# Dense layer: in-place split of x with two high buffers over four chunks, copy-out inside chunk 1, late weight pieces every second chunk

### Which function is being tuned?

```python
q, k, v: (4, 8, 576, 64)                       # attention
x = out_up + out_local                         # -> (2304, 512)
# the stage that the change acts in
h = x @ w_in                                   # (2304, 512) @ (512, 2048)
g = h * np.cos(h)
x2 = g @ w_out                                 # (2304, 2048) @ (2048, 512)
# experts
expert_idx = argmax(x2 @ w_gate)               # 8 experts, 512 -> 1024 -> 512
out[mask] = gate_w * (maximum(x2[mask] @ w1[e], 0) @ w2[e])
```

### Which lines change?

`x_lo` now lies over `xT` itself: the low part overwrites x in place for all tokens, and the room goes to a second `x_hi`. The split of the next block's x is done one quarter at a time inside chunks 3, 5, 7 and 9. `chunk` is cut into two functions on each engine, and the other work is put between the halves: the split of x, the copy of the accumulators (in chunk 1), and the late weight pieces, now in chunks 0, 2, ..., 10 of block 0. The loops over blocks take two blocks per turn. The first expert's weights are loaded in another order, as they share memory with `xT`.

```diff
+SPLIT_AT = (3, 5, 7, 9)
+        x_lo = nc.alloc_sbuf_tensor_at("x_lo", [P, KC, N], F32R, offset=base + 128 * KIB)
-        x_hi = place("x_hi", [P, KC, BT], F32R)
-        x_lo = place("x_lo", [P, KC, BT], F32R)
+        x_hi = [place(f"x_hi{i}", [P, KC, BT], F32R) for i in range(2)]
...
# sync: first expert's pieces
-            sp.wait_ge(xs_lo, KC * BLOCKS)
-                for n in range(4):
-                    ... load piece n
+                sp.wait_ge(xs_lo, KC * BLOCKS)
+                sp.wait_ge(h_done, FC * (BLOCKS - 1))
+                for n in (0, 3, 5, 7):
+                    load(n)
+                sp.wait_ge(h_done, FC * BLOCKS)
+                for n in (1, 2):
+                    load(n)
                 store_x2(BLOCKS - 1)
-                for n in range(4, PIECES_E):
-                    ... load piece n
+                for n in (4, 6):
+                    load(n)
...
# scalar
-            def split_x(j, k):
-                if k == 0:
-                    at_least(act, h_done, FC * j)
-                act.activation(x_hi[:, k, :], xT[:, k, bass.ds(j * BT, BT)], ACT.Copy).then_inc(xs_hi, 1)
+            def split_x(j, par, k):
+                at_least(act, h_done, FC * (j - 1))
+                act.activation(x_hi[par][:, k, :], xT[:, k, bass.ds(j * BT, BT)], ACT.Copy).then_inc(xs_hi, 1)
-            def ff_block(j, last):
+            def ff_block(j, par, last):
                 for f in range(FC):
-                    if f == FC - 1 and not last:
-                        for k in range(KC):
-                            split_x(j + 1, k)
-                    chunk(FC * j + f, f % 2)
+                    n = FC * j + f
+                    chunk_turns(n, f % 2)
                     if f == 1 and not (isinstance(j, int) and j == 0):
                         evacuate(j - 1)
-                    if isinstance(j, int) and j == 0 and f < PIECES_FF - PIECES_EARLY:
-                        split_ff(PIECES_EARLY + f)
-                        if PIECES_EARLY + f + 1 < PIECES_FF:
-                            load_piece(PIECES_EARLY + f + 1)
+                    if f in SPLIT_AT and not last:
+                        split_x(j + 1, 1 - par, SPLIT_AT.index(f))
+                    if isinstance(j, int) and j == 0 and f % 2 == 0 and f // 2 < PIECES_FF - PIECES_EARLY:
+                        split_ff(PIECES_EARLY + f // 2)
+                    chunk_cos(n, f % 2)
+                    if isinstance(j, int) and j == 0 and f % 2 == 0 and PIECES_EARLY + f // 2 + 1 < PIECES_FF:
+                        load_piece(PIECES_EARLY + f // 2 + 1)
...
# vector
-                dve.tensor_tensor(x_lo[:, k, :], xT[:, k, bass.ds(j * BT, BT)], f32(x_hi[:, k, :]),
-                                  ALU.subtract).then_inc(xs_lo, 1)
+                cut = bass.ds(j * BT, BT)
+                dve.tensor_tensor(x_lo[:, k, cut], xT[:, k, cut], f32(x_hi[par][:, k, :]), ALU.subtract).then_inc(xs_lo, 1)
-                    if f == FC - 1 and not last:
-                        for k in range(KC):
-                            split_x(j + 1, k)
-                    chunk(FC * j + f, f % 2)
+                    n = FC * j + f
+                    chunk_angle(n, f % 2)
+                    if f in SPLIT_AT and not last:
+                        split_x(j + 1, 1 - par, SPLIT_AT.index(f))
+                    if isinstance(j, int) and j == 0 and f % 2 == 0 and f // 2 < PIECES_FF - PIECES_EARLY:
+                        split_ff(PIECES_EARLY + f // 2)
+                    chunk_times(n, f % 2)
                     if 3 <= f < 3 + TT and not (isinstance(j, int) and j == 0):
                         x2T_copy(TT * (j - 1) + f - 3)
-                    if isinstance(j, int) and j == 0 and f < PIECES_FF - PIECES_EARLY:
-                        split_ff(PIECES_EARLY + f)
...
# scalar, vector and tensor alike
-            with act.Fori(1, BLOCKS - 1) as j:
-                ff_block(j, False)
+            with act.Fori(0, BLOCKS // 2 - 1) as jj:
+                ff_block(2 * jj + 1, 1, False)
+                ff_block(2 * jj + 2, 0, False)
```

More of the change, by code:

```diff
@@ L451, in load_expert, with load @@
                     sp.dma_start(dst, src).then_inc(rawe_in[n], 16)
-            sp.wait_ge(xs_lo, KC * BLOCKS)
             def expert_zero_and_last_rows():
-                for n in range(4):
-                    src = moe2_w1[0, n * P:(n + 1) * P, :]
-                    sp.dma_start(raw_e[:, n, :], src).then_inc(rawe_in[n], 16)
-                store_x2(BLOCKS - 1)
-                for n in range(4, PIECES_E):
[L461 to L464, removed]
+                def load(n):
+                    if n < KC:
+                        sp.dma_start(raw_e[:, n, :], moe2_w1[0, n * P:(n + 1) * P, :]).then_inc(rawe_in[n], 16)
+                    else:
+                        c = 2 * (n - KC)
+                        sp.dma_start(raw_e[:, n, :].rearrange("p (c n) -> p c n", c=2),
+                                     moe2_w2[0, c * P:(c + 2) * P, :].rearrange("(c p) n -> p c n", c=2))\
+                            .then_inc(rawe_in[n], 16)
+                sp.wait_ge(xs_lo, KC * BLOCKS)
[5 more added lines that the diff above has]
+                    load(n)
+                store_x2(BLOCKS - 1)
+                for n in (4, 6):
+                    load(n)
             expert_zero_and_last_rows()
@@ L711, in _, with chunk_turns @@
                 if PAIR_ALL - KC <= i < PAIR_ALL:
-                    split_x(0, i - PAIR_ALL + KC)
-            def chunk(n, r):
+                    split_x(0, 0, i - PAIR_ALL + KC)
+            def chunk_turns(n, r):
                 act.wait_ge(h_done, n + 1)
@@ L720, in chunk, with chunk_cos @@
                     .then_inc(turns_done, 1)
+            def chunk_cos(n, r):
                 act.wait_ge(angle_done, n + 1)
@@ L737, in _ @@
             act.wait_ge(x_out, 2 * B * PAIRS)
-            def ff_block(j, last):
+            def ff_block(j, par, last):
                 for f in range(FC):
-                    if f == FC - 1 and not last:
-                        for k in range(KC):
-                            split_x(j + 1, k)
-                    chunk(FC * j + f, f % 2)
+                    n = FC * j + f
+                    chunk_turns(n, f % 2)
                     if f == 1 and not (isinstance(j, int) and j == 0):
                         evacuate(j - 1)
-                    if isinstance(j, int) and j == 0 and f < PIECES_FF - PIECES_EARLY:
-                        split_ff(PIECES_EARLY + f)
-                        if PIECES_EARLY + f + 1 < PIECES_FF:
-                            load_piece(PIECES_EARLY + f + 1)
-            ff_block(0, False)
-            with act.Fori(1, BLOCKS - 1) as j:
-                ff_block(j, False)
-            ff_block(BLOCKS - 1, True)
+                    if f in SPLIT_AT and not last:
[5 more added lines that the diff above has]
+                        load_piece(PIECES_EARLY + f // 2 + 1)
+            ff_block(0, 0, False)
+            with act.Fori(0, BLOCKS // 2 - 1) as jj:
+                ff_block(2 * jj + 1, 1, False)
+                ff_block(2 * jj + 2, 0, False)
+            ff_block(BLOCKS - 1, 1, True)
             evacuate(BLOCKS - 1)
@@ L897, in _, with chunk_angle @@
                 if PAIR_ALL - KC <= i < PAIR_ALL:
-                    split_x(0, i - PAIR_ALL + KC)
-            def chunk(n, r):
+                    split_x(0, 0, i - PAIR_ALL + KC)
+            def chunk_angle(n, r):
                 h = ps_h[r][:, 0:BT]
@@ L910, in chunk, with chunk_times @@
                                          in1=angle[r][:, :], op0=ALU.mult, op1=ALU.add).then_inc(angle_done, 1)
+            def chunk_times(n, r):
                 dve.wait_ge(cos_done, n + 1)
-                dve.tensor_tensor(turns[r][:, :], angle[r][:, :], h, ALU.mult).then_inc(g_done, 1)
+                dve.tensor_tensor(turns[r][:, :], angle[r][:, :], ps_h[r][:, 0:BT], ALU.mult).then_inc(g_done, 1)
             def x2T_copy(t):
@@ L916, in x2T_copy, with ff_block @@
                 dve.tensor_copy(x2T[:, :, :], ps_x2T[:, :].rearrange("p (c n) -> p c n", c=KC)).then_inc(x2T_out, 1)
-            def ff_block(j, last):
+            def ff_block(j, par, last):
                 for f in range(FC):
-                    if f == FC - 1 and not last:
-                        for k in range(KC):
-                            split_x(j + 1, k)
-                    chunk(FC * j + f, f % 2)
+                    n = FC * j + f
[5 more added lines that the diff above has]
+                    chunk_times(n, f % 2)
                     if 3 <= f < 3 + TT and not (isinstance(j, int) and j == 0):
                         x2T_copy(TT * (j - 1) + f - 3)
-                    if isinstance(j, int) and j == 0 and f < PIECES_FF - PIECES_EARLY:
-                        split_ff(PIECES_EARLY + f)
[L928 to L931, removed]
+            ff_block(0, 0, False)
+            with dve.Fori(0, BLOCKS // 2 - 1) as jj:
```

(28 more changed lines are left out.)

### What did one profiled run look like?

One profiled execution on the slowest core, in us unless ns is written; L12 is line 12 of the kernel. 1 busy time (PEld: TensorE's weight loads), 2 busy tenths in 40 slices (PEclk: granted clock), 3 DMA queues, 4 the chain that ended last, 5 costly groups with the idle time before them and its releaser, 6 DMA issues.

```text
span 934.6 us, 16363 instructions
## 1 busy us (share of the span) xinstructions
PE 834.2 (89%) x5833; PEld 709.8 (76%) x5834; DVE 546.9 (59%) x835; ACT 400.1 (43%) x686; POOL 336.8 (36%) x440
## 2 busy tenths in 40 slices
PE   3868877899999999999999999934999999999996
PEld 2657656678899799798799889723888888888884
DVE  1999885666556656656656646564634625526521
ACT  3777664434334424423423433340543524525521
POOL 4998883443333333333323323301122212221221
PEclk9898897999999999999999999965999999999999
DMA  9899870200000000000000030036625526336111
GB/s 179 182 216 210 171 137 23 80 20 1 34 1 1 34 0 0 34 0 0 12 22 0 0 124 1 1 124 202 214 68 195 171 81 218 111 136 220 39 39 35
DMA packets 89020, 77.96 MB, mean 83 GB/s; under 512 B 64014, under 2 KB 68622, under 8 KB 88976
## 3 DMA queue, kind: packets, MB, share of 16 engines
q1 hardware_dynamic: 81968, 57.97, 23.4%
q0 software_dynamic: 3680, 11.02, 3.5%
q10 hardware_dynamic: 3328, 8.39, 2.8%
HBM read 67.91 MB, written 10.49 MB: 84 GB/s over the span
## 4 chain that ended last, share of the span: by engine, by line
PE 69%; DVE 18%; ACT 6%; issue 3%; DMA 1%; SPq 1%; POOL 1%; DVEq 0%; ACTq 0%; POOLq 0%
PE psum L1194 17%; PE psum L1208 17%; PE psum L1288 13%; PE psum L1305 13%; DVE angle L909 2%; PE psum L1297 2%; PE psum L1223 2%; DVE angle L906 1%; DVE turns L904 1%; ACT angle L722 1%; DVE probs L843 1%; DVE sum_l L847 1%; DVE max_l L840 1%; PE psum L1276 1%; ACT probs L657 1%
## 5 line engine op out<-in xcount | busy, mean ns | idle before, releaser
L1194 PE MATMUL psum<-x_hi,w_in 128*128 128x384 f32 x768 | 218.4, 345 | 10.2 <-DVE turns L912 9.0
L1208 PE MATMUL psum<-w_out,g_hi 128*128 128x512 f32 x576 | 182.0, 397 | 9.4 <-ACT x L734 6.4
L722 ACT ACTIVATE angle<-angle 128x384 f32<-128x384 f32 x96 | 50.4, 525 | 257.0 <-DVE angle L909 257.0
L565 POOL TENSOR_SCALAR g_hi<-turns 128x384 fp32r<-128x384 f32 x96 | 53.5, 558 | 289.4 <-DVE turns L912 287.0
L1194 PEld LDWEIGHTS psum<-x_hi,w_in 128*128 128x128 f32 x768 | 142.1, 189 | 20.0 <-DVE turns L912 14.2
L1194 PE MATMUL psum<-x_lo,w_in 128*128 128x384 f32 x384 | 130.5, 340 | 0.0
L1208 PEld LDWEIGHTS psum<-w_out,g_hi 128*128 128x128 f32 x576 | 106.4, 188 | 30.7 <-ACT x L734 6.1
L912 DVE TENSOR_TENSOR turns<-angle,psum 128x384 f32<-128x384 f32 x96 | 53.2, 555 | 120.4 <-ACT angle L724 120.4
L1288 PE MATMUL psum<-w,xg_hi 128*128 128x512 f32 x352 | 113.8, 405 | 1.4 <-DVE xg_lo L1028 1.4
L1305 PE MATMUL psum<-w,hT_hi 128*128 128x512 f32 x352 | 114.0, 405 | 0.0
L1208 PE MATMUL psum<-w_out,g_lo 128*128 128x512 f32 x288 | 113.8, 395 | 0.0
(11 more groups left out here) (153 smaller groups left out, 1250.5 us busy)
## 6 DMA issues: line engine op xcount, KB each, us to landing
raw_e<-in_moe_w_dram SPq DMA_DIRECT2D x64, 512.0 KB, 5.8
q_nat<-in_q_dram SPq DMA_DIRECT2D x32, 144.0 KB, 4.5
k_nat<-in_k_dram SPq DMA_DIRECT2D x32, 144.0 KB, 4.6
v_grp<-in_v_dram SPq DMA_DIRECT2D x16, 288.0 KB
x_rows<-x SPq DMA_DIRECT2D x18, 256.0 KB, 2.1
v_win<-in_v_dram SPq DMA_DIRECT2D x64, 70.0 KB
raw<-in_moe_w_in_dram ACTq DMA_DIRECT2D x8, 512.0 KB, 5.4
raw<-in_moe_w_out_dram ACTq DMA_DIRECT2D x8, 512.0 KB, 3.6
```

Source lines behind the costliest of these rows:

```text
L565: pool.tensor_scalar(g_hi[r][:, :], turns[r][:, :], 1.0, 1.0, ALU.mult, ALU.mult).then_inc(ghi_done, 1)
L722: act.activation(angle[r][:, :], angle[r][:, :], ACT.Abs).then_inc(act_step, 1)
L1194: ins = pe.matmul(ps_h[r][:, 0:BT], w_in[:, a, k, cut], x[:, k, :], start=k == 0 and a == 0 and x is x_hi, stop=k == KC - 1 and a == 1)
L1208: ins = pe.matmul(ps_acc[t][:, :], g[r][:, cut], w_out[:, f, a, :], start=f == 0 and g is g_hi and a == 0, stop=f == FC - 1 and g is g_lo)
```

### What were the times without the change?

| | before |
|---|---|
| median of 3 runs | 937.94 us (934.33 to 939.65) |
| the profiled execution's own time | 936.4 us |
| its span | 934.6 us |
| TensorE matmul busy | 834.2 us, 89% of the span |
| VectorE, ScalarE, GpSimd busy | 59%, 43%, 36% |
| chain that ended last | TensorE 69%, VectorE 18%, ScalarE 6% |
| mean granted TensorE clock | 0.957 of full speed |

### What happened to the run time?

Faster: a run takes 2.2% less time than it did.

| | before | after |
|---|---|---|
| median | 936.13 us (933.75 to 939.65, 4 runs) | 915.66 us (912.45 to 918.28, 4 runs) |
| ratio | | 0.9776, 95% interval 0.9752 to 0.9800 |
| span of the profiled execution | 934.6 us | 914.7 us |
| TensorE, VectorE, ScalarE on the chain that ended last | 69%, 18%, 6% | 82%, 11%, 2% |
| mean granted TensorE clock | 0.957 | 0.949 |

What follows compares the result with a forecast made beforehand. TensorE was taken to set the dense layer's time as long as g comes in time. Boundaries 12.4 plus block 0 9.4, less 2 held back, gave about 20 us saved: 918 us, 8 in 10 between 912 and 925.

Steps and rivals of the forecast that it cites:

- block 0: Dense layer's first block, chunks 2 to 15: 64.1 us instead of 54.7, so 9.4 us lost to six weight pieces behind six chunks.
- the boundaries: Between dense-layer blocks: TensorE starves, losing about 1.4 us at the first and 2.75 us at each other four, 12.4 us recoverable.
- the 1 us held back for the fuller loop: Dense-layer loop: 1 us subtracted from the expected gain for small delays from the inserted work.
- burst and then copy-out: At block boundaries: four x splits on ScalarE and VectorE before chunk 15, then copy-out behind chunk 1, cause the loss.
- 1 held back for a gap filled wholly: Block 0: 1 us of the 9.4 left unclaimed because a weight piece fills VectorE's gap wholly.
- The other side: ScalarE and VectorE's cosine loop: inserted work stretches about 80 chunks from 4.21 to 4.5 us, 941 us; slower by over 0.5%: 0.02.

### Why was the prediction right?

Forecast: 918 us, 912 to 925. Measured: 915.66 us. The main cause of the gain is that the old order is gone, in which ScalarE and VectorE did side work (splits of x, late weight pieces, the copy-out) one after the other with the cosine steps, while each of them stood idle for the other inside every chunk. Their loop then ran late or slower than TensorE's 4.2 us a chunk (5.73 us with a weight piece behind it), and TensorE waited for g and for its accumulators. With the side work in the gaps TensorE is busy for 71.10 of 71.10 us in a block. Putting the split burst and the copy-out back together took the kernel to 927.66 us, putting the weight pieces back to 922.19 us.

The sum came out closer than its terms. Forecast were 19.8 us, and the traced spans differ by 19.9; but block 0 gave 2.0 us less than forecast, and this was made up by 0.5 us more at the boundaries, by the 1 us held back for the fuller loop and by some 0.6 us outside the counted parts, mostly a shorter gather of rows for the experts. That the errors cancelled is luck; the mechanism is not.

**Block boundaries, forecast 12.4 us, traced 12.9.** Blocks came from 74.0 to 71.13 us, four times, and the first boundary gave about 1.5. The reading of the cause was right too, burst and then copy-out, and the runs sharpened it. With only the burst back, blocks were 71.9 us apart; with only the copy-out back, 71.5; with both back, 73.6. The burst makes the loop late by less than TensorE has in hand, and only a late loop makes the copy-out behind chunk 1 keep TensorE waiting (6.5 us over five boundaries with both back, as before the change). With a second `x_hi` buffer, either part of the change alone would have saved most of the loss.

**Block 0, forecast 8.4 us (9.4 lost, less 1 held back for a gap filled wholly), traced 6.4.** The mechanism is shown: with the six pieces back behind chunks 0 to 5 the kernel took 922.19 us, its block 0 6.4 us longer. With them behind every second chunk it took 923.22 us, and between the halves of each of chunks 0 to 5 917.40 us. It is mainly the place that counts. The size was off because the prediction took TensorE at full clock from 163.7 us on. In the trace after, the granted clock is 0.50 (1.2 GHz) from 163.5 to 169.8 us, behind a wait of 2.6 us for g, and one group of hidden matmuls and most of an accumulate ran at half rate: 4.2 and 3.1 us instead of 2.1 each, 3.1 us more in all. The trace before has a wait of 3.05 us at the same place and full clock behind it. Had this trace had it too, the estimate is 6.4 + 3.1 = 9.5 us, so the full 9.4 us that block 0 had lost, and the 1 us held back for a filled gap wasn't needed. Other traces bear this out. With only the burst back block 0 took 87.7 us, and with only the copy-out back 87.1; the clock averaged 0.72 over 6 us behind the fill in both, which costs 1.7 us, and with that and the 0.75 and 0.36 us of a boundary taken off (the first boundary counted like the others) about 85 us are left, as 88.1 - 3.1 gives. With the pieces behind each of chunks 0 to 5 TensorE had time to spare, and the half clock cost nothing: block 0 took 94.5 us with an average of 0.72 over 6.1 us, and as much at full clock in the kernel before, its first boundary's 1.5 us taken off.

**The 1 us held back for a fuller loop** was not needed either. No wait of TensorE is left at the boundaries.

**The other side**, a loop stretched to 4.5 us in 80 chunks, did not come. The loop of ScalarE and VectorE takes 3.95 us where nothing is put in and TensorE doesn't hold it up, and 3.92 us in a chunk of the changed kernel with a weight piece between the halves (sine steps at 176.04 and 179.96 us). With a piece behind the chunk it takes 5.74 us.

The Trainium skill, TensorE: Matmul & The Clock Gate, Part 1, says that the moment of a clock change depends on a window that runs free of the kernel, and that it varies between runs of one kernel. These runs agree in the second point, as far as their mean clocks show it: the two faster of the changed kernel's four (912.45 and 914.90 us) had a mean granted clock of 0.959 and 0.960, the two slower (916.42 and 918.28 us) 0.949. The kernel with only the copy-out back had 912.41 and 913.37 us at 0.961 and 0.960, and 918.75 and 921.03 us at 0.946. So in these two kernels some 5 us of spread go with the clock. In others the link is looser: with the pieces between the halves of each of chunks 0 to 5 two runs at 0.950 and 0.949 took 914.84 and 919.01 us. Why the clock falls in one execution and not in the next wasn't tested.

### What carries over to other kernels?

Where two engines hand a value back and forth inside a loop, each has a gap that is idle in every turn; side work up to that length was free inside the gap, if its input had landed (where the loads of the pieces came late, chunks took 4.8 to 5.2 us), while between turns a piece of 1.05 us on ScalarE and 1.21 us on VectorE cost 1.79 us. Look for the loop's own period against the period of the engine that it feeds (here 3.95 and 4.2 us): with so little slack, two delays that are small one by one (0.75 and 0.36 us a block) can cost more than twice their sum together (2.5 us). When you price such a delay, take its length from a stretch in the same phase, not from one in which the loop is already late.

### What did the hardware show unexpectedly?

VectorE's last angle step, which reads two operands from SBUF, takes 0.56 us when GpSimd is idle, 0.67 to 0.69 us when it overlaps GpSimd's work a little, and 1.25 to 1.41 us when it starts just behind the start of GpSimd's `g_lo` (1.02 us). The step before it, with one of its operands in PSUM, took 0.55 to 0.57 us in all these chunks, also where it overlapped `g_lo`. The Trainium skill, SBUF — State Buffer, SBUF: two separate sides, says that a VectorE operation with two SBUF inputs and a GpSimd operation that reads SBUF take turns at a shared pair of ports for the whole instruction. The durations here agree: in both traces the step takes 0.41 us plus the part of GpSimd's instruction that was left when it started (0.27 left, 0.68; 0.85 left, 1.26), so 0.15 us less than its own 0.56 us and that part.

Two inputs are not the only case. The first VectorE step of a chunk (`turns<-turns`) has a single input, in SBUF, and takes 0.35 us alone, but 0.76 us with 0.55 us of `g_lo` left and 1.17 us with 0.95 left.

So a loop of ScalarE and VectorE that runs late, in the wrong phase to GpSimd, also becomes longer by 0.6 to 0.7 us a chunk. That is a large part of why the copy-out behind chunk 1 had been expected to cost about 1 us a boundary by itself, where it cost 0.36.
